# Delta-rule attention with two MLPs: keys loaded transposed, norms taken from the grams' diagonal

## What was changed

Keys are now loaded twice: transposed and padded to 64 features per head (`k_t`, straight into `kq_t`), and with tokens on partitions (`k_tok`) for the state update. Neither is normalised. The mask of the key gram now keeps the diagonal, which holds the squared norms in the lanes; beta is scaled by 1/norm squared, v by the norm. Queries are padded on the host as well, in one load instead of two. The stages "kT" and the squares, sums and scaling of the keys are gone; "norms" and "values" are new. For the ELU ScalarE now makes relu(1 - exp(h)), and VectorE subtracts it from max(h, 0) in one operation. Half of the second part's gram sources moves from ScalarE to VectorE, and a step's gram evictions are cut after two thirds of its products, not half, so that pairs stay together. The "columns" start two steps later, in 22 groups.

```diff
-    at[0] = [("kT", g) for g in range(PAIRS // 4)]
...
-        at[4 + n // 3].append(("source", (n, 1)))
-    at[5] += [("lanes", 0), ("lanes", 1)]
-    at[6] += [("lanes", 2)]
+        at[4].append(("source", (n, 1)))
+    at[5] += [("lanes", 0)]
+    at[7] += [("norms", 2), ("lanes", 1), ("lanes", 2)]
...
-    for n, r in enumerate(column_groups(23)):
-        at[6 + (n + 1) // 2].append(("columns", r))
+    for n, r in enumerate(column_groups(22)):
+        at[8 + n // 2].append(("columns", r))
+    for b in ALL:
+        at[VALUES + b].append(("values", b))
...
+def source_by_dve(i, it):
+    return i[1] == 1 and (it == 0 or i[0] >= SUBS // 2)
...
-        n = sum(sum(counts[:n + 1]) <= sum(counts) / 2 for n in range(len(counts)))
+        n = sum(sum(counts[:n + 1]) <= sum(counts) * 2 / 3 for n in range(len(counts)))
...
+            def load_tokens(it):
+                since(sp, slot_filled, filled_before(it))
+                sp.dma_start(k_sb[:, 0:B * HD], k_tok[it, :, :]).then_inc(k_in, 16)
...
             def load_keys(it):
-                sp.wait_ge(kn_ready, KEY_PARTS + it - 1)
-                sp.dma_start(k_sb[:].rearrange("p h d -> p (h d)"), k_tok[it, :, :]).then_inc(k_in, 16)
+                if it:
+                    sp.wait_ge(slot_filled, filled_before(it - 1) + 1 + max(
+                        n for n, x in enumerate(table(it - 1).slots) if x[0] in ("gramK", "gramQ", "resid")))
+                sp.dma_start(kq_t[:, :, 0, :], k_t[it, :, :, :]).then_inc(kt_in, 16)
...
-                for half in range(2):
-                    sp.dma_start(kq_t[HALF * half:HALF * half + D, :, 1, :], q_t[it, half, :, :, :]).then_inc(q_in, 16)
-                sp.dma_start(beta_sb[:], beta_tok[it, :, :]).then_inc(beta_in, 16)
+                sp.dma_start(kq_t[:, :, 1, :], q_t[it, :, :, :]).then_inc(q_in, 16)
...
-                    nc.scalar.activation(e_sb[:], h_ps[s % 2][:], ACT.Exp).then_inc(act_ready, 1)
+                    nc.scalar.activation(e_sb[:], h_ps[s % 2][:], ACT.Exp).then_inc(exp_ready, 1)
+                    act.wait_ge(exp_ready, it * FC + s + 1)
+                    nc.scalar.activation(e_sb[:], e_sb[:], ACT.Relu, scale=-1.0, bias=1.0).then_inc(act_ready, 1)
...
+            def norms(i, it):
+                if i == 0:
+                    linked(1, it)
+                    nc.vector.tensor_scalar(n2[:], g_lane.rearrange("p i t -> p (i t)")[:, bass.DynSlice(0, SUB, step=SUB + 1)],
+                                            -1.0, 0.0, ALU.mult, ALU.max).then_inc(n2_ready, 1)
...
+                if i == 2:
...
+                    nc.vector.reciprocal(scaled_beta[:], norm[:]).then_inc(rnorm_ready, 1)
+                    dve.wait_ge(beta_in, it * 16 + 16)
+                    dve.wait_ge(rnorm_ready, it + 1)
+                    nc.vector.tensor_tensor(beta_lane_sb[:], betal_sb[:], scaled_beta[:], ALU.mult).then_inc(beta_scaled, 1)
+                    nc.vector.transpose(norm_sb[:], norm[:]).then_inc(norm_tok_ready, 1)
+                    dve.wait_ge(beta_scaled, 2 * it + 1)
+                    nc.vector.tensor_tensor(betal_sb[:], beta_lane_sb[:], scaled_beta[:], ALU.mult).then_inc(beta_scaled, 1)
+                    dve.wait_ge(beta_scaled, 2 * it + 2)
+                    nc.vector.transpose(beta_sb[:], betal_sb[:]).then_inc(beta_tok_ready, 1)
...
-                        nc.vector.tensor_scalar(e_sb[:], e_sb[:], 1.0, -1.0, ALU.min, ALU.add).then_inc(em1_ready, 1)
-                        dve.wait_ge(em1_ready, it * FC + s + 1)
                         dve.wait_ge(g_lo_ready, CREDIT + it * STEPS + s)
                         nc.vector.scalar_tensor_tensor(out=g_sb[:], in0=h_ps[s % 2][:], scalar=0.0, in1=e_sb[:],
-                                                       op0=ALU.max, op1=ALU.add).then_inc(g_ready, 1)
+                                                       op0=ALU.max, op1=ALU.subtract).then_inc(g_ready, 1)
...
-                if stage == "kT":
-                    pe.wait_ge(kn_ready, KEY_PARTS + it if it else i + 1)
-                    for a in range(4):
-                        p = 4 * i + a
-                        last = nc.tensor.transpose(ps[:, a * P:(a + 1) * P],
-                                                   kn[:, 2 * p:2 * p + 2, :].rearrange("p h d -> p (h d)"), ident[:])
```

More of the change, by code:

```diff
@@ L35 @@
 CREDIT = 1
-CONSTS_POOL, CONSTS_DVE = 13, 3
+MASKS = 10
+CONSTS_POOL, CONSTS_DVE = MASKS + 3, 3
 BANKS = 3
@@ L60 @@
 LATE = 21
+VALUES = 10
+KEYS_FREE = 20
 def make_groups():
@@ L91, in make_schedule @@
         at[8 + n].append(("clear", n))
-    for n, r in enumerate(column_groups(23)):
-        at[6 + (n + 1) // 2].append(("columns", r))
+    for n, r in enumerate(column_groups(22)):
+        at[8 + n // 2].append(("columns", r))
+    for b in ALL:
+        at[VALUES + b].append(("values", b))
     at[FC - 1] = at[FC - 1][:RESID_BEFORE] + at[FC - 1][-2:-1] + at[FC - 1][RESID_BEFORE:-2] + at[FC - 1][-1:]
-    at[18] = [("inverse", 0)]
-    at[19] = [("inverse", 1), ("place", 0), ("place", 1)]
-    at[20] = [("place", 2), ("place", 3)]
+    at[19] = [("inverse", 0)]
+    at[20] = [("inverse", 1), ("place", 0)]
+    for r in range(1, SUBS):
+        at[20 + r].append(("place", r))
     for n, group in enumerate(GROUPS):
@@ L102, in make_schedule @@
     return at
-NORM_SCHEDULE = {9: "squares", 22: "sums", 23: "roots", 25: "reciprocals", STEPS - 1: "keys"}
-NORMS = list(NORM_SCHEDULE.values())
 SCHEDULE = make_schedule()
 STAGES = [x for s in range(STEPS) for x in SCHEDULE[s]]
-EMPTIED_BY = {"kT": "act", "gram": "dve", "resid": "dve", "solve": "act", "yT": "dve",
+EMPTIED_BY = {"gram": "dve", "resid": "dve", "solve": "act", "yT": "dve",
               "state": "dve", "sweep": "dve"}
 def make_first_block():
[L119 to L122, removed]
+    keys = [("gramK", j) for j in range(2 * PAIRS // 4)]
     first, second = HALVES
@@ L126, in make_first_block @@
     read = keys + [("source", (n, part)) for part in range(2) for n in range(SUBS)]
-    read += [("lanes", n) for n in range(3)] + [("clear", n) for n in range(CLEARS)]
+    read += [("lanes", 0)] + [("norms", n) for n in (1, 2)] + [("lanes", 1), ("lanes", 2)] + [("values", b) for b in ALL]
+    read += [("clear", n) for n in range(CLEARS)]
     read += [("columns", r) for r in column_groups(23)] + [("inverse", n) for n in range(2)] + [("place", n) for n in range(SUBS)]
@@ L131, in make_first_block @@
         read += [("sweep", (r, first)), ("sweep", (r, second)), ("solve", (r, first)), ("solve", (r, second))]
-        read += [("sums", 1)] * (r == 1) + [("reciprocals", 1)] * (r == 3) + [("gramQ", j) for j in now]
+        read += [("gramQ", j) for j in now]
     read += outputs
@@ L171, in first_banks @@
     for n, (stage, i) in enumerate(slots):
-        if stage in ("kT", "gramK"):
+        if stage == "gramK":
             banks.append(n % 7)
@@ L216, in rows_placed_before @@
     return sum(len(rows_placed(who, n)) for n in range(it))
-PRODUCTS = {"sourc": 0, "clear": 0, "lanes": 0, "place": 0, "colum": 0, "inver": 0, "kT": 4, "gram": 0.5,
+PRODUCTS = {"sourc": 0, "clear": 0, "lanes": 0, "norms": 0, "value": 0, "place": 0, "colum": 0, "inver": 0, "gram": 0.5,
             "resid": PAIRS_B}
@@ L245, in halves @@
     if sum(counts) and s not in FRONT:
-        n = sum(sum(counts[:n + 1]) <= sum(counts) / 2 for n in range(len(counts)))
+        n = sum(sum(counts[:n + 1]) <= sum(counts) * 2 / 3 for n in range(len(counts)))
     else:
-        n = len(stages) - (stages[-1:] != [] and stages[-1][0] in ("columns", "lanes"))
+        n = len(stages) - (stages[-1:] != [] and stages[-1][0] in ("columns", "lanes") and stages[-1] != ("lanes", 0))
     return stages[:n], stages[n:]
@@ L319, in delta_rule_and_two_mlps @@
         state = sb("state", [P, PAIRS, 2 * D])
+        betal_sb = sb("betal_sb", [P, SUB])
+        scaled_beta = sb("scaled_beta", [P, SUB])
+        beta_lane_sb = sb("beta_lane_sb", [P, SUB])
         beta_sb = sb("beta_sb", [P, HEADS])
-        betal_sb = sb("betal_sb", [P, SUB])
-        n2 = sb("n2", [P, HEADS])
-        norm = sb("norm", [P, HEADS])
+        n2 = sb("n2", [P, SUB])
+        norm = sb("norm", [P, SUB])
+        norm_sb = sb("norm_sb", [P, HEADS])
         root = sb("root", [P, HEADS])
@@ L351, in delta_rule_and_two_mlps @@
         consts_pool, consts_dve = sem("consts_pool"), sem("consts_dve")
+        kt_in, k_in, v_in, q_in, beta_in = sem("kt_in"), sem("k_in"), sem("v_in"), sem("q_in"), sem("beta_in")
+        n2_ready, root_ready, tiny_ready = sem("n2_ready"), sem("root_ready"), sem("tiny_ready")
+        quotient_ready, root_refined, norm_ready = sem("quotient_ready"), sem("root_refined"), sem("norm_ready")
         norm_eps_ready, rnorm_ready = sem("norm_eps_ready"), sem("rnorm_ready")
[L353 to L356, removed]
+        beta_scaled, beta_lane_ready, beta_tok_ready = sem("beta_scaled"), sem("beta_lane_ready"), sem("beta_tok_ready")
```

(128 more changed lines are left out.)

66 lines of the change are left out of this document (8 added, 58 removed).

## The computation

```python
# attention, B=4, H=8, S=768, D=48
k_n = k / (np.linalg.norm(k, axis=-1, keepdims=True) + 1e-06)
state = np.zeros((B, H, D, D))
for t in range(S):
    kt, vt, bt = k_n[:, :, t], v[:, :, t], beta[:, :, t, None]
    y[:, :, t] = einsum('bhd,bhde->bhe', q[:, :, t], state)
    v_old = einsum('bhde,bhd->bhe', state, kt)
    state = state + bt[:, :, :, None] * einsum('bhd,bhe->bhde', kt, vt - v_old)
x = y.transpose(0, 2, 1, 3).reshape(3072, 384)
# two MLPs, 384 -> 2048 -> 384
h = x @ w_in;  g = np.where(h > 0, h, np.exp(np.minimum(h, 0)) - 1);  x = g @ w_out
h = x @ w_in2; g = h * (1 / (1 + np.exp(-1.702 * h)));                return g @ w_out2
```

## Baseline

| of the profile before | |
|---|---|
| profiled execution, its span | 1029.59 us, 1027.9 us |
| PE, PEld busy | 987.7 us (96%), 802.0 us (78%) |
| DVE, ACT, POOL busy | 670.4 us (65%), 450.0 us (44%), 68.3 us (7%) |
| key transposes on PE (L1029), mean of one | 273 ns, modelled |
| ELU: exp on ACT (L639), minimum on DVE (L855), x96 each | 597 ns, 421 ns |
| cast of g to its high part on ACT (L646), x192 | 623 ns |
| keys' load k_sb, queries' loads kq_t, issue to landing | 768 KB in 6.7 us, 384 KB in 6.5 us |

### Its profile

How to read it: one execution, slowest core, us unless ns; L and a number is a source line. 1 busy time by engine, 2 the same in 40 slices (tenths; PEclk the granted TensorE clock), 3 DMA queues, 4 the chain that set the end, 5 groups by cost and what they waited for, 6 DMA issues and landing times.

```text
span 1027.9 us, 23472 instructions
## 1 busy us (share of the span) xinstructions
PE 987.7 (96%) x9702; PEld 802.0 (78%) x9702; DVE 670.4 (65%) x1564; ACT 450.0 (44%) x672; POOL 68.3 (7%) x38
## 2 busy tenths in 40 slices
PE   5399999999999999999999999999999999999998
PEld 4376778788788878788878788878778888888887
DVE  6977799565587754678754668853669754444433
ACT  4144664653453543363543355353354354332422
POOL 6022000350000020000020000020000000000000
PEclk9699999999999999999999999999999999999999
DMA  9007576667665755866654957554756565476662
GB/s 294 31 4 233 188 273 240 222 222 215 204 195 153 200 156 125 247 180 173 185 156 124 262 158 197 164 163 146 193 170 189 167 182 156 128 227 189 195 192 70
DMA packets 79561, 184.18 MB, mean 179 GB/s; under 512 B 9056, under 2 KB 26464, under 8 KB 79456
## 3 DMA queue, kind: packets, MB, share of 16 engines
q1 hardware_dynamic: 79456, 182.68, 59.8%
HBM read 152.76 MB, written 29.88 MB: 178 GB/s over the span
## 4 chain that ended last, share of the span: by engine, by line
PE 84%; DVE 11%; ACT 2%; issue 2%; DMA 0%; ACTq 0%; DVEq 0%; SPq 0%
PE y_ps L1144 35%; PE h_ps L1125 35%; PE slot L1085 3%; PE slot L1054 2%; PE slot L960 2%; PE slot L1038 1%; PE y_ps L944 1%; DVE lanes L780 1%; PE slot L1064 1%; DVE inv_lane L786 1%; DVE g_sb L858 1%; DVE g_lo L874 1%; DVE w_hl L845 1%; PE slot L1029 1%; DVE gq L737 1%
## 5 line engine op out<-in xcount | busy, mean ns | idle before, releaser
L1144 PE MATMUL y_ps<-g_hi,w_hl 128*128 128x512 f32 x1152 | 366.1, 399 | 0.5 <-DVE g_lo L874 0.5
L1125 PE MATMUL h_ps<-x_hi,w_hl 128*128 128x512 f32 x1152 | 360.6, 397 | 4.6 <-DVE g_sb L863 1.9
L1125 PEld LDWEIGHTS h_ps<-x_hi,w_hl 128*128 128x128 f32 x1152 | 212.2, 188 | 52.1 <-issue 8.4
L646 ACT CAST g_hi<-g_sb 128x512 fp32r<-128x512 f32 x192 | 119.6, 623 | 301.9 <-DVE g_sb L858 149.8
L1144 PEld LDWEIGHTS y_ps<-g_hi,w_hl 128*128 128x128 f32 x1152 | 210.4, 188 | 47.2 <-issue 1.0
L1144 PE MATMUL y_ps<-g_lo,w_hl 128*128 128x512 f32 x576 | 225.5, 392 | 0.0
L1125 PE MATMUL h_ps<-x_lo,w_hl 128*128 128x512 f32 x576 | 222.7, 393 | 0.0
L874 DVE TENSOR_TENSOR g_lo<-g_sb,g_hi 128x512 fp32r<-128x512 f32 x192 | 135.0, 703 | 85.5 <-ACT g_hi L646 84.7
L863 DVE TENSOR_TENSOR g_sb<-h_ps,e_sb 128x512 f32<-128x512 f32 x96 | 66.1, 688 | 98.9 <-ACT e_sb L641 97.9
L1144 PEld LDWEIGHTS y_ps<-g_lo,w_hl 128*128 128x128 f32 x576 | 108.2, 188 | 23.9
L1125 PEld LDWEIGHTS h_ps<-x_lo,w_hl 128*128 128x128 f32 x576 | 108.3, 188 | 23.1
(11 more groups left out here) (132 smaller groups left out, 864.3 us busy)
## 6 DMA issues: line engine op xcount, KB each, us to landing
w_hl<-w_parts SPq DMA_DIRECT2D x320, 384.0 KB, 3.3
w_parts<-w_hl SPq DMA_DIRECT2D x32, 768.0 KB, 4.6
w_raw<-w_in SPq DMA_DIRECT2D x32, 192.0 KB, 2.5
w_raw<-w_out SPq DMA_DIRECT2D x32, 192.0 KB, 3.2
k_sb<-k_tok SPq DMA_DIRECT2D x6, 768.0 KB, 6.7
kq_t<-q_t SPq DMA_DIRECT2D x12, 384.0 KB, 6.5
v_sb<-v_tok SPq DMA_DIRECT2D x6, 768.0 KB, 7.7
y_out<-out_sb SPq DMA_DIRECT2D x18, 256.0 KB, 3.9
```

What stands on the lines that cost most here:

```text
L646: nc.scalar.copy(g_hi[:, g_buffer(s), :], g_sb[:]).then_inc(g_hi_ready, 1)
L1125: last = nc.tensor.matmul(h_ps[s % 2][:], w_hl[:, 0, ring, w, c * P:(c + 1) * P], x[:, m, c, :], start=(c, n) == order[0], stop=(c, n) == ...
L1144: last = nc.tensor.matmul(y_ps[c][:], w_hl[:, 1, ring, w, cols], g[:, g_buffer(s), :], start=f == 0 and n == 0, stop=f == FC - 1 and n == 2)
```

## Timing with the edit

New time over old: 0.9883, so faster.

The changed kernel takes 1016.99 us (median of four runs, 1016.21 to 1017.48), beside 1028.51 us for the kernel before in the same comparison: a ratio of 0.9883, 95% interval 0.9871 to 0.9894, 11.5 us less. The span of its profiled execution is 1015.2 us (before: 1027.9 us, so 12.7 us between the two profiled executions).

What follows compares the result with a forecast made beforehand. Away from the first block TensorE was taken as the bound, the first block as a serial chain. 9.2 (transposes) + 4 (earlier start) + 3 (norm work) = 16 us saved, about 1013 us; range 1006 to 1020 us.

Steps and rivals of the forecast that it cites:

- priced a transpose at 0.115 us: Later blocks, TensorE: one transpose with one product takes 0.34 us, less 0.226 us for the product, leaves about 0.115 us.
- eighty transposes: Sixteen key transposes in each of five later blocks leave TensorE's stream, saving 9.2 us.
- the second term: First block's serial chain: 4 us saved by grams starting sooner, and 3 us by norm work leaving the chain.
- the earlier start: First block: grams start when transposed keys land, at 7 to 8 us, norms come later; 4 us saved.
- two pieces of norm work: Reduction at 58.87 us and key scaling at 79.81 us, 1.75 us each, leave the chain: 3 us after some ScalarE loss.
- The key scaling: 1.75 us at 79.81 us, said to leave the first block's chain; part of the 3 us.
- The reduction of 1.75 us: At 58.87 us, said to leave the first block's chain; part of the 3 us.
- I count nothing: ELU's minimum moves to ScalarE: chain from h to g grows 0.2 us, within over a step of middle-block slack; no effect.
- the strongest way to a slower kernel: ScalarE behind in steps 1 to 4, or query load after step 0: TensorE waits 4 us per block, 1033 us; slower 0.05.

## Looking back

### Why the prediction held, and which of its terms were off

The main cause of the gain is that the key transposes left TensorE's stream, which has next to no gaps in the later blocks: of the 12.7 us between the two profiled executions 7.0 lie in blocks 1 to 4, where 64 transposes, priced by making each twice in the kernel before, are 7.3 us. The second cause, nearly as large, is the first block's shorter chain, 5.6 us. The prediction priced a transpose at 0.115 us, from the distance between two transposes with one product between them, less the product; it did not take the 0.27 us that the profile gives as the length of one, which would have made 22 us of eighty. With each transpose made twice in the kernel before, blocks 1, 2 and 3 became 1.8 us longer each, which is 0.115 us per transpose. In the changed kernel the two blocks without other disturbance (3 and 4) became 2.33 us shorter each: 1.8 us of transposes, and 0.5 us of a wait for VectorE's gram evictions that the prediction did not have in its sum. Blocks 1 and 2 gained less, 1.58 and 0.80 us; waits of 0.5 and 1.3 us in their state products, of unknown cause, make up most of the difference.

The sum counted eighty transposes, as if block 0's MLPs were full like a middle block, and there it fails. With each transpose made twice, block 0's MLPs took 155.54 us instead of 155.60, since in the kernel before TensorE had a wait of 1.42 us for VectorE soon behind them, and this wait went. The whole of that run, 10.0 us more, is near to the forecast partly by chance: two waits of unknown cause, 1.9 us together, came in where block 0 had cost nothing.

The first block's serial chain was the second term, forecast as 4 us for the earlier start and 3 us for two pieces of norm work of 1.75 us each. The block's attention output came 5.58 us earlier, and the start alone is 5.5 of it: the product of the lanes with beta began at 21.33 us, not 26.87. This is read from the trace; no run changed the first block alone. The key scaling, one of the two pieces, lay in block 0's MLPs (at 79.81 us, behind the attention output at 72.51), and what it gave there is not shown by itself. The reduction of 1.75 us gave nothing to the first block, although it stood on the chain of waits. VectorE's timeline shows why. Before:

```profile
58.87 1.75 DVE L713 TENSOR_REDUCE n<-out_sb 128x32 f32<-128x1536 f32 x1
60.66 0.69 DVE L730 TENSOR_TENSOR gq<-slot,mask 128x512 f32<-128x512 f32 x1
61.38 2.26 DVE L817 TENSOR_TENSOR u_sb<-v_sb,h_ps 32x384 f32<-32x384 f32 x4
```

and after:

```profile
53.42 0.69 DVE L748 TENSOR_TENSOR gq<-slot,mask 128x512 f32<-128x512 f32 x1
55.80 2.26 DVE L846 TENSOR_TENSOR u_sb<-v_sb,h_ps 32x384 f32<-32x384 f32 x4 [1.69 <-PE h_ps L1050]
```

Without the reduction VectorE waits 1.69 us there for TensorE's products. The reduction had just filled that wait.

The step that failed is the one that let VectorE and ScalarE out of the sum: "I count nothing" for moving the ELU's minimum from VectorE to ScalarE, with more than a step of slack in the chain from h to g. Slack of the chain was the wrong question; the load of VectorE per step was the right one. With the minimum put back on VectorE the changed kernel took 1024.75 us instead of 1016.99, so that most of the gain of 11.5 us hangs on the move. In every later block TensorE then waited again for the gram evictions (0.5 us, four times between 260 and 1000 us), as in the kernel before. In block 0, where VectorE also makes sixteen weight splits of 0.96 us, TensorE's waits for g and its low part were 7.2 us instead of 4.3.

What the forecast of 1013 us lacked against the measured 1017 is in block 0's MLPs, which gained 0.22 us where the sum had 1.8 for sixteen transposes, and the key scaling beside. The prediction had named, as the strongest way to a slower kernel, ScalarE falling behind in steps 1 to 4 or the larger query load coming late; TensorE did wait, but for VectorE, and in steps 10 to 13 and 20 of block 0. The new scaling of v stood last in its steps, so that VectorE no longer had a column group to do while ScalarE cast g. With the scaling ahead of the columns, and nothing else changed, the kernel took 1012.89 us, 4.1 us less, and block 0's MLPs 3.6 us less. In step 20 the copy of the first inverse piece now met GpSimd's weight split and held TensorE up by 2.2 us. The kernel before had lost about as much at this place, 1.9 us of waiting for g, so this is a loss that stayed rather than a new one. With the split made to wait for the copy, TensorE's wait was 0.72 us and the products behind it ran at full clock, 3.0 us in all; longer waits for the next solves took 1.5 us of it back, block 0's MLPs were 1.5 us shorter, and the kernel took 1014.63 us. The two edits were not tried together.

That the measured time lies well inside the forecast range is thus in part luck. The sum had nothing for the two largest effects of VectorE's load, the 7.8 us that hang on the moved minimum and the 4.1 us lost to the place of the new stage, and half of its 3 us for norm work gave nothing; against these stand the earlier start, 5.5 us instead of 4, and 2.1 us of waits for gram evictions that went unforeseen.

### What to carry to other kernels

Where one engine's stream has no gaps, price what you remove by the distance between starts, not by the durations, count only the stretches that are without gaps, and then ask of each other engine whether its work per step still fits into that step, since new work there takes back the gain. A stage that fills another engine's latency is part of the schedule: before adding a stage, look at what stands in each wait, and keep it standing there. And an item on the chain of waits is only worth the time to the next releaser behind it, which the 1.75 us reduction with its 1.69 us wait shows.

### What the hardware showed unexpectedly

VectorE's copy of 1.05 us took 2.52 us beside GpSimd's subtraction, and that one took 2.73 us instead of 1.84; with the two kept apart the copy was back at 1.05. The Trainium skill, page "SBUF — State Buffer", section "Who interferes with whom", says that the two engines share a pair of ports, which VectorE needs for an instruction with two inputs in SBUF or in a two-port mode, and that the first to come keeps the pair for its whole instruction while the other is blocked. The trace agrees: VectorE's product of two SBUF operands ended at 179.05 us, GpSimd's record then runs to 180.73, 1.7 us later, and the copy ends 0.9 us after that, at 181.61, which is near to the 1.84 and 1.05 us that each takes alone. Whether the copy, which has one input, ran in a two-port mode no run here shows.

After the wait of 2.2 us TensorE's granted clock was not full. Stretches of the changed kernel (the stretch and its length; busy time and count of PE, PEld, DVE, ACT and POOL; granted clock, DMA share, GB/s):

```profile
170.00:179.00 9.00, 9.00 (x42) 7.44 (x41) 8.31 (x23) 3.22 (x5) 1.00 (x1) 1.00 0.98 342
...
181.70:186.30 4.60, 4.54 (x74) 3.70 (x75) 1.20 (x2) 4.00 (x5) 1.84 (x1) 0.63 0.82 293
186.30:190.00 3.70, 3.70 (x77) 2.88 (x76) 1.05 (x2) 2.89 (x6) 0.00 (x0) 1.00 0.87 314
```

It had been at its upper level of 2.4 GHz (1.00) and came back to it; between 181.70 and 186.30 us the mean of 0.63 says that most of the stretch ran at the lower level of 1.2 GHz. Nine second products took 3.64 us there (182.65 to 186.29). In the run with the split held back, where TensorE waited 0.72 us, the same nine took 2.18 us (179.93 to 182.11), and the clock was 1.00 in the stretches that follow. So the wait of 2.2 us cost about 1.5 us more than its length. The kernel before shows the like after its wait of 1.9 us at 184.8 us: the granted clock was 0.51 between 187.9 and 191.3 us.
